# The first loads, waits and fills of a delta-rule attention kernel put in another order

**Profiler page.** The page is one execution under the profiler, slowest core; times in us unless marked ns, Lnnn a source line. Parts: engine busy times, 40 slices in busy tenths (PEclk is TensorE's granted clock), DMA queues, the critical chain, the costliest instruction groups (busy, mean ns, idle before and its releaser), DMA issues. The chain is left out here.

```text
span 1205.0 us, 24540 instructions
## 1 busy us (share of the span) xinstructions
PE 1131.3 (94%) x10176; PEld 971.6 (81%) x10176; DVE 531.2 (44%) x1216; ACT 441.4 (37%) x1038; POOL 369.8 (31%) x319
## 2 busy tenths in 40 slices
PE   2799999999999889999999999689999999999998
PEld 1588888888888777888778877579999999999997
DVE  4688888788887513211111111043433434343332
ACT  2477777676776511110011100033332323233332
POOL 3566667677777511133451000140010100000000
PEclk9999999999999979999999999989999999999999
DMA  6122223333330369999989640120000000000000
GB/s 109 21 41 39 37 37 68 81 81 81 74 81 16 108 251 349 377 368 375 377 284 335 224 156 27 46 79 1 27 27 27 27 1 27 1 27 1 27 1 27
DMA packets 130558, 130.69 MB, mean 108 GB/s; under 512 B 78280, under 2 KB 116880, under 8 KB 130448
## 3 DMA queue, kind: packets, MB, share of 16 engines
q1 hardware_dynamic: 120448, 105.72, 28.9%
q0 software_dynamic: 5536, 17.31, 4.1%
q10 hardware_dynamic: 4464, 6.10, 1.4%
HBM read 129.70 MB, written 21.43 MB: 125 GB/s over the span
## 5 line engine op out<-in xcount | busy, mean ns | idle before, releaser
L1501 PE MATMUL mlp_ps<-xg_t,win 128*128 128x512 f32 x864 | 216.3, 397 | 1.4 <-DVE xg_t L1574 1.4
L1512 PE MATMUL mlp_ps<-wout,sq_hl 128*128 128x384 f32 x1152 | 215.4, 336 | 0.0
L1512 PEld LDWEIGHTS mlp_ps<-wout,sq_hl 128*128 128x128 f32 x1152 | 204.2, 188 | 7.2
L1501 PEld LDWEIGHTS mlp_ps<-xg_t,win 128*128 128x128 f32 x864 | 161.5, 190 | 32.2 <-DVE xg_t L1574 1.8
L1232 PEld LDWEIGHTS expert_ps<-xs_t,w_sb 128*128 128x128 f32 x1488 | 173.5, 194 | 8.9 <-ACT xs_t L1258 1.0
L1232 PE MATMUL expert_ps<-xs_t,w_sb 128*128 128x128 f32 x1488 | 173.8, 277 | 0.6 <-ACT xs_t L1258 0.6
L1242 PE MATMUL expert_ps<-w_sb,ht_sb 128*128 128x384 f32 x496 | 165.1, 486 | 0.0
L1242 PEld LDWEIGHTS expert_ps<-w_sb,ht_sb 128*128 128x128 f32 x496 | 91.8, 190 | 57.5
L1581 DVE TENSOR_TENSOR sq<-relu 128x512 f32<-128x512 f32 x96 | 66.5, 692 | 160.9 <-ACT relu L1539 154.8
L767 DVE TENSOR_TENSOR p_cur<-newt,cst 128x256 f16<-128x256 f32 x288 | 109.0, 420 | 46.8 <-PE newt L413 43.4
L1539 ACT ACTIVATE relu<-mlp_ps 128x512 f32<-128x512 f32 x96 | 57.3, 597 | 171.9 <-PE mlp_ps L1501 171.5
...
...
## 6 DMA issues: line engine op xcount, KB each, us to landing
...
```

Of the source, the lines that this page charges most:

```text
L1501: mm = pe.matmul(ps[:, 4 + f % 2, :], win[:, a, kd, f * P:(f + 1) * P], xg_t[:, par, b, kd], start=(kd == 0 and a + b == 0), stop=(kd == K ...
L1512: mm = pe.matmul(ps[:, t, 0:DM], sq_hl[:, f % RING, a, t * P:(t + 1) * P], wout[:, b, f], start=(f == 0 and a + b == 0), stop=(f == K2 - 1 ...
```

**Starting point.**

| | us |
|---|---|
| median of 3 runs | 1204.73 |
| lowest and highest | 1204.06, 1205.07 |
| the profiled execution | 1206.8 |
| span of its trace | 1205.0 |
| PE busy in the span | 1131.3 (94%) |
| DVE, ACT, POOL busy | 531.2, 441.4, 369.8 |

**Computes.**

```python
# attention: q, k, v are (4, 8, 768, 48), beta is (4, 8, 768)
k_n = k / (np.linalg.norm(k, axis=-1, keepdims=True) + 1e-06)
for t in range(S):
    y[:, :, t] = np.einsum('bhd,bhde->bhe', q[:, :, t], state)
    v_old = np.einsum('bhde,bhd->bhe', state, kt)
    state = state + bt[:, :, :, None] * np.einsum('bhd,bhe->bhde', kt, vt - v_old)
# routing: x is y as (3072, 384), expert_emb is (8, 384)
xn = x / (np.linalg.norm(x, axis=-1, keepdims=True) + 1e-06)
en = expert_emb / (np.linalg.norm(expert_emb, axis=-1, keepdims=True) + 1e-06)
logits = xn @ en.T / tau
expert_idx = np.argmax(logits, axis=1)
# experts: out[mask] = gate * (relu(x[mask] @ w1[e]) @ w2[e])
# dense:   relu(x @ w_in) ** 2 @ w_out
```

**Change tried.**

1. SP issues the first k ahead of everything, and k, q and v have semaphores of their own; the first q waits for the memset of `q_pad` alone, which is POOL's first now. The embedding and tau follow behind the first v.
2. The first turn of a step waits for `k_pad` and for q, not for `kb_nat`; the state's update waits for `kb_nat` instead.
3. The fill of `p_cur` writes the odd blocks alone (half of the elements, in short blocks) and stands behind the norm of step 0 instead of step 1. The memset of `state` stands behind the first `kb_nat`.
4. The embedding: DVE's sum of squares and ACT's root move into pass -1, the norm, PE's turn and ACT's copy of `emb_t` into pass 0, with ACT's two copies to `count_w`.

```diff
-    s_in = [sem("s_in0"), sem("s_in1"), sem("s_in2"), sem("s_in3")]
-    s_setup = sem("s_setup")
+    s_k_in = [sem(f"s_k_in{b}") for b in range(4)]
+    s_q_in = [sem(f"s_q_in{b}") for b in range(4)]
+    s_v_in = [sem(f"s_v_in{b}") for b in range(4)]
+    s_beta = sem("s_beta")
+    s_beta_ps = sem("s_beta_ps")
+    s_emb_t = sem("s_emb_t")
+    s_count_w = sem("s_count_w")
...
+        load_k(0)
         sp.dma_start(cst[:, :], consts).then_inc(s_const, 16)
         sp.dma_start(beta_rows[:, :, :], beta.rearrange("b h (c t) -> (b h c) t", t=P)
-                     .rearrange("(two p) t -> p two t", two=2)).then_inc(s_small, 16)
+                     .rearrange("(two p) t -> p two t", two=2)).then_inc(s_beta, 16)
+        sp.wait_ge(s_zero, 1)
+        load_q(0)
+        load_k(1)
+        load_v(0)
         sp.dma_start(emb_rows[:, :], emb).then_inc(s_small, 16)
...
-
-        def load(n):
-            c, b = divmod(n, B)
-            wait(sp, s_r0, n - 3)
-            if n == 0:
-                sp.wait_ge(s_zero, 1)
-            rows = slice(c * P, (c + 1) * P)
-            for dst, src in ((k_raw[:, b], k), (q_pad[:, b, :, 0:D], q), (v_raw[:, b], v)):
-                sp.dma_start(dst, src[b, :, rows, :].rearrange("h p d -> p h d")).then_inc(s_in[b], 16)
...
+        load_q(1)
+        load_v(1)
+
         def clear(piece):
+            sp.wait_ge(s_zero, 3)
             rows = sorted_x[E * sh.CAP:, :].rearrange("(p r) d -> p r d", p=P)[:, 2 * piece:2 * piece + 2, :]
             sp.dma_start(rows, rt.zeros[:, :].unsqueeze(1).to_broadcast([P, 2, DM])).then_inc(s_fill, 16)
...
-        pool.memset(rt.zeros[:, :], 0.0)
-        for pad in (q_pad, k_pad):
-            pool.memset(pad[:, :, :, :], 0.0)
+        pool.memset(q_pad[:, :, :, :], 0.0).then_inc(s_zero, 1)
+        pool.memset(k_pad[:, :, :, :], 0.0)
         pool.memset(kb_nat[:, :, :, :], 0.0).then_inc(s_zero, 1)
-        pool.wait_ge(s_zero, 1)
+        pool.memset(rt.zeros[:, :], 0.0).then_inc(s_zero, 1)
+        pool.wait_ge(s_zero, 2)
...
-            if n == 0:
-                pool.wait_ge(s_setup, 3)
...
-            if n == 1:
-                pool.memset(state[:, :, :, :], 0.0).then_inc(s_init, 1)
+            if n == 0:
+                pool.wait_ge(s_beta, 17)
             pool.tensor_tensor(kb_nat[:, n % B, :, 0:D], k_pad[:, n % 2, :, 0:D],
                                beta_cols(n, slice(0, H)).to_broadcast([P, H, D]), ALU.mult).then_inc(s_kb, 1)
+            if n == 0:
+                pool.memset(state[:, :, :, :], 0.0).then_inc(s_init, 1)
...
-        mm.then_inc(s_en_ps, 1)
-        pe.wait_ge(s_en, 8)
-        for kd in range(KD):
-            mm = pe.transpose(back_ps[:, 1, kd * E:(kd + 1) * E], emb_rows[:, kd * P:(kd + 1) * P], ident[0:E, 0:E])
-        mm.then_inc(s_en_ps, 1)
+        mm.then_inc(s_beta_ps, 1)
...
+        def turn_emb():
+
+            pe.wait_ge(s_en, 8)
+            for kd in range(KD):
+                mm = pe.transpose(y_ps[:, kd * E:(kd + 1) * E], emb_rows[:, kd * P:(kd + 1) * P], ident[0:E, 0:E])
+            mm.then_inc(s_en_ps, 1)
...
             if p == 0:
-                pe.wait_ge(s_kb, n + 1)
+                pe.wait_ge(s_kpad, n + 1)
+                pe.wait_ge(s_q_in[n % B], 16 * (n // B + 1))
...
+            if n == 0:
+                pe.wait_ge(s_emb_t, 1)
...
+            pe.wait_ge(s_kb, n + 1)
...
-        pe.wait_ge(s_setup, 3)
...
+            if n == 0:
+                turn_emb()
...
-        act.wait_ge(s_const, 16)
-        act.copy(rt.count_w[:, 0], cst[:, cs.UPPER:cs.UPPER + P])
-        act.copy(rt.count_w[:, 1], cst[:, cs.ONES:cs.ONES + P]).then_inc(s_setup, 1)
-        act.wait_ge(s_en, 1)
-        act.activation(emb_n[:, 1:2], emb_n[:, 0:1], ACT.Sqrt).then_inc(s_en, 1)
-        act.wait_ge(s_en_ps, 1)
...
+        def keep_beta():
+            act.wait_ge(s_beta_ps, 1)
+            act.copy(beta_t[:, :], back_ps[:, 0, 0:192]).then_inc(s_beta, 1)
+
+        def root_emb():
+            act.wait_ge(s_en, 1)
+            act.activation(emb_n[:, 1:2], emb_n[:, 0:1], ACT.Sqrt).then_inc(s_en, 1)
+
+        def keep_emb():
+            act.copy(rt.count_w[:, 0], cst[:, cs.UPPER:cs.UPPER + P])
+            act.copy(rt.count_w[:, 1], cst[:, cs.ONES:cs.ONES + P]).then_inc(s_count_w, 1)
+            act.wait_ge(s_en_ps, 1)
+            act.copy(emb_t[:, :, :], y_ps[:, 0:KD * E].rearrange("p (k e) -> p k e", e=E)).then_inc(s_emb_t, 1)
...
-            act.wait_ge(s_in[n % B], 48 * (n // B + 1))
+            act.wait_ge(s_k_in[n % B], 16 * (n // B + 1))
...
+            if n == -1:
+                root_emb()
...
+            if n == 0:
+                keep_emb()
             root(n + 3)
+            if n == -3:
+                keep_beta()
...
-        dve.wait_ge(s_const, 16)
-        dve.wait_ge(s_small, 48)
-        dve.tensor_tensor_reduce(out=y_sq[0:E, :], in0=emb_rows[:, :], in1=emb_rows[:, :], scale=1.0, scalar=0.0,
...
-        dve.wait_ge(s_en, 2)
-        reciprocal_norm(emb_n[:, 0:1], emb_n[:, 1:2], [emb_n[:, i:i + 1] for i in (2, 3, 4, 5)], s_en, 2)
-        dve.reciprocal(emb_n[:, 6:7], emb_n[:, 5:6]).then_inc(s_kchain, 1)
-        dve.wait_ge(s_kchain, 1)
-        dve.reciprocal(tau_sb[:, 1:2], tau_sb[:, 0:1]).then_inc(s_tau, 1)
...
+        def norm_emb():
+
+            dve.wait_ge(s_small, 32)
+            dve.tensor_tensor_reduce(out=y_sq[0:E, :], in0=emb_rows[:, :], in1=emb_rows[:, :], scale=1.0, scalar=0.0,
+                                     op0=ALU.mult, op1=ALU.add, accum_out=emb_n[:, 0:1]).then_inc(s_en, 1)
+            dve.reciprocal(tau_sb[:, 1:2], tau_sb[:, 0:1]).then_inc(s_tau, 1)
+            dve.tensor_copy(rt.base[:, :], cst[:, cs.REGION:cs.REGION + E]).then_inc(rt.s_base, 1)
+
+        def scale_emb():
+            dve.wait_ge(s_en, 2)
+            reciprocal_norm(emb_n[:, 0:1], emb_n[:, 1:2], [emb_n[:, i:i + 1] for i in (2, 3, 4, 5)], s_en, 2)
+            dve.reciprocal(emb_n[:, 6:7], emb_n[:, 5:6]).then_inc(s_tau, 1)
+            dve.wait_ge(s_tau, 2)
+            dve.tensor_scalar(emb_rows[:, :], emb_rows[:, :], emb_n[:, 6:7], tau_sb[:, 1:2], ALU.mult, ALU.mult)\
+               .then_inc(s_en, 1)
...
-            if n == 1:
+            if n == 0:
+                dve.wait_ge(s_const, 16)
                 for level in range(1, LEVELS):
-                    ins = dve.tensor_copy(p_cur[:, level - 1], ident.unsqueeze(1).to_broadcast([P, H, P]))
+                    own = odd_blocks(ident.unsqueeze(1), level)
+                    ins = dve.tensor_copy(odd_blocks(p_cur[:, level - 1], level),
+                                          own.to_broadcast([P, H] + list(own.shape[2:])))
                 ins.then_inc(s_init, 1)
...
+            if n + p == 0:
+                dve.wait_ge(s_beta, 17)
...
+            dve.wait_ge(s_v_in[n % B], 16 * (n // B + 1))
...
+            if n == -1:
+                norm_emb()
+            if n == 0:
+                scale_emb()
...
```

More of the change, by code:

```diff
@@ L233, in _, with load_k, load_q, load_v @@
     def _(sp):
+        def load_k(n):
+            c, b = divmod(n, B)
+            sp.dma_start(k_raw[:, b], k[b, :, c * P:(c + 1) * P, :].rearrange("h p d -> p h d")).then_inc(s_k_in[b], 16)
+        def load_q(n):
+            c, b = divmod(n, B)
+            sp.dma_start(q_pad[:, b, :, 0:D], q[b, :, c * P:(c + 1) * P, :].rearrange("h p d -> p h d"))\
+              .then_inc(s_q_in[b], 16)
+        def load_v(n):
+            c, b = divmod(n, B)
+            sp.dma_start(v_raw[:, b], v[b, :, c * P:(c + 1) * P, :].rearrange("h p d -> p h d")).then_inc(s_v_in[b], 16)
+        def load(n):
+            wait(sp, s_r0, n - 3)
+            load_k(n)
+            load_q(n)
+            load_v(n)
+        load_k(0)
         sp.dma_start(cst[:, :], consts).then_inc(s_const, 16)
         sp.dma_start(beta_rows[:, :, :], beta.rearrange("b h (c t) -> (b h c) t", t=P)
-                     .rearrange("(two p) t -> p two t", two=2)).then_inc(s_small, 16)
+                     .rearrange("(two p) t -> p two t", two=2)).then_inc(s_beta, 16)
[3 more added lines that the diff above has]
+        load_v(0)
         sp.dma_start(emb_rows[:, :], emb).then_inc(s_small, 16)
         sp.dma_start(tau_sb[:, 0:1], tau.rearrange("(o x) -> o x", o=1).to_broadcast([E, 1])).then_inc(s_small, 16)
-        def load(n):
-            c, b = divmod(n, B)
-            wait(sp, s_r0, n - 3)
-            if n == 0:
-                sp.wait_ge(s_zero, 1)
-            rows = slice(c * P, (c + 1) * P)
-            for dst, src in ((k_raw[:, b], k), (q_pad[:, b, :, 0:D], q), (v_raw[:, b], v)):
-                sp.dma_start(dst, src[b, :, rows, :].rearrange("h p d -> p h d")).then_inc(s_in[b], 16)
-        for n in range(2):
-            load(n)
+        load_q(1)
+        load_v(1)
         def clear(piece):
+            sp.wait_ge(s_zero, 3)
             rows = sorted_x[E * sh.CAP:, :].rearrange("(p r) d -> p r d", p=P)[:, 2 * piece:2 * piece + 2, :]
@@ L369, in _ @@
```

(26 more changed lines are left out.)

6 lines of the change are left out of this document (1 added, 5 removed).

**Forecast.** Bound, at the start, by a chain of single steps each waiting for the one before, up to the first `a_h`: 9.98 us gained less 0.85 is 9.1, from median 1204.73 to 1195.6 us, range 1192.2 to 1198.2.

**Outcome.** New time over old: 0.994, so faster.

| | before | changed |
|---|---|---|
| median, us | 1204.90 (4 runs) | 1198.03 (4 runs) |
| lowest and highest | 1204.06, 1206.45 | 1196.52, 1198.72 |
| the profiled execution | 1206.8 | 1196.52 |
| span of its trace | 1205.0 | 1194.7 |

The ratio is 0.994, with a 95% interval of 0.9923 to 0.9957: 6.9 us less, where 9.1 were forecast (1195.6, range 1192.2 to 1198.2). The two profiled executions lie 10.3 us apart, since the one of before lies above its median and the one of the changed kernel is the lowest of its four; what they differ in beyond 6.9 has to be kept out of the explanation.

What follows compares the result with a forecast made beforehand.

Steps and rivals of the forecast that it cites:

- what comes back: In the first pass: embedding work on DVE, PE and ACT adds 0.85 us, between 0.3 and 1.7.
- dearer switch: At the first Sqrt: ACT's table load takes twice 1.28 us, Sqrt and fill come 1.3 later, 1196.9 us; chance 0.05.
- (a): DVE scaling the embedding ahead of the first transpose: 1.57 us against 1.26 idle, 0.3 more.
- (b): PE's three small turns amid the first pass's Newton steps: 0.25 us, between 0 and 0.5.
- (c): ACT copying `count_w` twice and `emb_t` in the first pass: 0.3 us on the path, between 0 and 0.7.
- The clock: A stretch at 1.2 GHz falls elsewhere: 1.6 us either way, 1194.0 or 1197.2; chance 0.04 for downward.
- my own sign of being wrong: The distance from the first `a_h` to the end differs from before by more than 2 us.
- a first k that isn't first: At the start: the first k finishes only with the constants, at 6.2, everything slips 2.4 us: 1198.0; chance 0.06.
- a fill that isn't halved: Fill of `p_cur` at the start: 643 ns per copy, alternating with POOL, 1.8 us later: 1197.4; chance 0.10.
- No turns: At the fill: DVE's copies run at 643 ns without disturbing POOL, 1.3 us earlier: 1194.3; chance 0.25.
- Slower: A long low-clock stretch enters the passes, costing half its length; 26 us would give 1208.6; chance 0.02.
- Absorbed: Something later waits for a fixed time and takes up 7 us or more: 1203 or above; chance 0.03.

**Why the prediction was right, and which term failed.**

The start held, step by step, and partly by luck:

| step | forecast | changed kernel |
|---|---|---|
| first k there, the Square | 3.84 | 3.57 |
| first Sqrt, table load ahead of it | 5.72 | 5.41 |
| last reciprocal | 7.01 | 6.70 |
| constants there | 6.2 | 7.7 |
| `k_pad` | 7.45 | 7.86 |
| first `kq_t` copy | 9.65 | 9.95 |
| the fill | 7.13 to 12.25 | 7.76 to 12.48 |
| first `aq`, behind fill and sum | 12.8 | 12.86 |
| first `a_h` | 23.82 | 23.88 |
| what comes back, up to the transpose | 0.3 | 2.86 |

*Compensations.* The constants came 1.5 late (1.24 + 6.5); I had counted only the k load's own data beside theirs. That put the fill 0.63 behind its forecast. In return it took 4.72, not 5.12, and the first `aq` followed 0.38 behind it instead of 0.55: 0.63 less 0.40 less 0.17 is the 0.06 by which the start missed. Half a copy took 0.42, not 0.35. And the turns weren't the ones that I had counted, with a copy between `kb_nat` and the memset. Three copies were through by 9.49, while POOL paused 0.51 for beta; the fourth began with `kb_nat` (9.38) and ended behind the memset (10.16 + 1.38 = 11.54):

```profile
9.41 2.40 DVE L779 CAST p_cur<-cst 128x512 f16<-128x512 f32 x1
```

So DVE waits out whole instructions of POOL, but two that follow each other closely can hold one copy. That the memset is one of them the run without it shows: there the fill took 3.36.

*The table load.* It starts at 4.11, directly behind the Square (3.57 + 0.52), and the Sqrt 1.30 later. The rival of a dearer switch is out. The drain that the Trainium skill adds ("ScalarE: Activation LUTs", What ACT_TABLE_LOAD costs) shows in no trace here.

*The failed term* is (a) of "what comes back in the first pass". I took the embedding's scaling from the kernel before, where it ran 1.57 us with POOL idle, set it against DVE's gap of 1.26, and wrote 0.3. At its new place POOL runs `tt_cur` and `a_l`, two instructions of over 2 us, and the lock that I had used for the fill applies: 2.86 us on the path. Term (b), PE's turns, was 0.46 for 0.25 up to the Newton step behind them. Term (c), ACT's copies at 0.3, was nothing on the path. The rows behind the second `a_h` (49.89 before, 41.98 now) are at the full clock in both traces, before and then now:

```profile
54.97 0.36 PE L451 MATMUL back_ps<-rhs_hi,tt_cur 128*128 128x48 bf16 x8 [0.66 <-ACT rhs_hi L622]
55.80 0.41 PE L413 MATMUL newt<-t_cur,a_h 128*128 128x64 f16 x8 [0.48 <-DVE t_cur L757]
```

```profile
47.39 0.36 PE L476 MATMUL back_ps<-rhs_hi,tt_cur 128*128 128x48 bf16 x8 [0.98 <-ACT rhs_hi L657]
47.90 0.41 PE L438 MATMUL newt<-t_cur,a_h 128*128 128x64 f16 x8 [0.15 <-DVE t_cur L804]
```

PE's product with `rhs_hi` comes 0.33 later behind the copies (5.41 behind `a_h` for 5.08), but the Newton step behind it waits for DVE's transpose and starts at 5.92 for 5.91. With 2.86 for 0.3, 0.46 for 0.25 and nothing for 0.3 the sum is 9.98 - 3.3 = 6.7; measured were 6.9, and 8.3 in the later comparison.

*The clock.* I had allowed 1.6 us either way for a low stretch in the passes, and that is the size found: 1.6 to 1.8 for the first rise, and stretches such as that of before at 232 to 240. That the other three runs of the changed kernel, at 1197.67 to 1198.72, had the late rise would fit and is not shown, as only one was profiled. The forecast's profile-to-profile difference of 9.1 against 10.3 is, by the same reading, the phase of the clock and says nothing for or against the sum. It also hid the failed term from my own sign of being wrong: from the first `a_h` to the end the two traces differ by only 0.4 us (1170.8 for 1171.2), as before's low stretches make up for the 2.0 us that the first pass lost.

*The rivals.* By the time alone, 1198.03, a first k that isn't first (1198.0) or a fill that isn't halved (1197.4) would have fitted better than the forecast; the rows decide. No turns: out, the fill stretches by POOL's memset. Not halved: out, 0.42 a copy against 643 ns for the whole one at its fastest. First k not first: out, the Square starts at 3.57. Slower: no long stretch entered the passes. Absorbed: out, the lead at the third `a_h` (8.5) is still there at the twelfth and at the end.

*Open.* Why the constants land after 5.2 us in one trace and 6.5 in another with the same list of loads; what makes the clock rise early or late.
